# Late groups of the last convolution stage computed from the sum and difference of their two frequency blocks

**Trace summary.** How to read it: one execution, slowest core, us unless ns; L and a number is a source line. 1 busy time by engine, 2 the same in 40 slices (tenths; PEclk the granted TensorE clock), 3 DMA queues, 4 the chain that set the end, 5 groups by cost and what they waited for, 6 DMA issues and landing times.

```text
span 1367.3 us, 20872 instructions
## 1 busy us (share of the span) xinstructions
PE 1359.0 (99%) x7391; PEld 1140.3 (83%) x7391; DVE 1119.2 (82%) x1403; ACT 1123.4 (82%) x1507; POOL 179.6 (13%) x200
## 2 busy tenths in 40 slices
PE   9999999999999999999999999999999999999999
PEld 8988888888888888888888888888888888888887
DVE  6889899578778877887888878888888878887888
ACT  3678888367878877888888888888888888888887
POOL 4547888310000000000000000000000000000000
PEclk9999999999999999999999999999999999999999
DMA  8548996620000000000000000000000000000000
GB/s 266 177 128 255 281 296 213 193 72 30 22 32 8 32 24 9 8 8 1 8 8 9 0 8 8 8 8 1 8 8 8 4 5 9 8 8 0 8 9 15
DMA packets 53550, 75.41 MB, mean 55 GB/s; under 512 B 5317, under 2 KB 37547, under 8 KB 53467
## 3 DMA queue, kind: packets, MB, share of 16 engines
q1 hardware_dynamic: 52299, 73.45, 17.2%
q10 hardware_dynamic: 1104, 0.73, 0.2%
q0 software_dynamic: 64, 0.07, 0.0%
HBM read 54.93 MB, written 19.23 MB: 54 GB/s over the span
## 4 chain that ended last, share of the span: by engine, by line
PE 96%; DMA 1%; DVE 1%; ACT 1%; issue 1%; POOL 0%; SPq 0%; ACTq 0%
PE ps L207 13%; PE ps L222 13%; PE ps L208 13%; PE ps L223 13%; PE ps L209 13%; PE ps L224 13%; PE ps L830 5%; PE ps L869 4%; PE ps L845 3%; PE ps L922 3%; PE ps L853 2%; PE ps L838 2%; PE ps L813 1%; DVE stage L421 0%; DMA a_u<-pos_t 0%
## 5 line engine op out<-in xcount | busy, mean ns | idle before, releaser
L435 DVE TENSOR_TENSOR g_lo<-stage,g_hi 128x1024 fp32r<-128x1024 f32 (+2 forms) x196 | 234.8, 1198 | 161.2 <-ACT g_hi L330 160.7
L207 PE MATMUL ps<-x_hi,w_hi 128*128 128x512 f32 (+2 forms) x800 | 310.6, 388 | 0.0
L222 PE MATMUL ps<-g_hi,w_hi 128*128 128x512 f32 (+2 forms) x800 | 308.9, 386 | 0.4 <-DVE g_lo L431 0.3
L208 PE MATMUL ps<-x_hi,w_lo 128*128 128x512 f32 (+2 forms) x800 | 307.5, 384 | 0.0
L223 PE MATMUL ps<-g_hi,w_lo 128*128 128x512 f32 (+2 forms) x800 | 307.2, 384 | 0.0
L209 PE MATMUL ps<-x_lo,w_hi 128*128 128x512 f32 (+2 forms) x800 | 307.1, 384 | 0.0
L224 PE MATMUL ps<-g_lo,w_hi 128*128 128x512 f32 (+2 forms) x800 | 307.1, 384 | 0.0
L340 ACT ACTIVATE relu<-ps 128x1024 f32<-128x1024 f32 (+2 forms) x200 | 201.6, 1008 | 105.7 <-PE ps L209 103.1
L421 DVE SCALAR_TENSOR_TENSOR stage<-stage,alpha_sb 128x512 f32<-128x512 f32 (+2 forms) x400 | 276.2, 732 | 0.3
L373 ACT ACTIVATE stage<-ps,sign_sb 128x512 f32<-128x512 f32 (+2 forms) x400 | 250.6, 672 | 2.0 <-PE ps L209 0.7
L468 DVE TENSOR_TENSOR g_lo<-g,g_hi 128x1024 fp32r<-128x1024 f32 (+2 forms) x200 | 239.5, 1198 | 12.3 <-ACT g_hi L361 12.2
(11 more groups left out here) (67 smaller groups left out, 1255.8 us busy)
## 6 DMA issues: line engine op xcount, KB each, us to landing
g_dram<-work SPq DMA_DIRECT2D x48, 256.0 KB, 3.6
work<-dft_back SPq DMA_DIRECT2D x66, 128.0 KB, 4.0
gt<-g_dram SPq DMA_DIRECT2D x10, 784.0 KB
gt<-x_seq SPq DMA_DIRECT2D x32, 196.0 KB
work<-v_seq SPq DMA_DIRECT2D x32, 196.0 KB
work<-dft_forward SPq DMA_DIRECT2D x49, 128.0 KB, 4.0
x<-x_gate SPq DMA_DIRECT2D x16, 390.0 KB, 4.9
out_t<-x SPq DMA_DIRECT2D x23, 256.0 KB, 2.0
```

Of the source, the lines that this page charges most:

```text
L207: nc.tensor.matmul(into[:, c, :t], w_hi[k][:, at], x_hi[layer][:, :t], start=True, stop=False)
L208: nc.tensor.matmul(into[:, c, :t], w_lo[k][:, at], x_hi[layer][:, :t], start=False, stop=False)
L222: nc.tensor.matmul(acc[layer][:, :t], w_hi[k][:, at], hi[:, c], start=first, stop=False)
L435: nc.vector.tensor_tensor(lo[:, :, :t], g2[at][:, :, :t], hi[:, :, :t].bitcast(FP32), ALU.subtract).then_inc(g2_lo_ready, 1)
```

**Timings so far.**

| what | value |
|---|---|
| median of 3 runs | 1368.34 us |
| the profiled execution | 1369.42 us |
| its span in the profile | 1367.3 us |
| PE busy | 1359.0 us (99%) |
| PE weight loads busy | 1140.3 us (83%) |
| DVE busy | 1119.2 us (82%) |
| ACT busy | 1123.4 us (82%) |
| POOL busy | 179.6 us (13%) |
| last conv stage (PE ps L922) on the chain that ended last | 4% |
| TensorE clock granted | 1.00 throughout |

**Reference program.**

```python
def _attn_ref(x, v, pos_emb, w1, w2):
    h_filt = (np.maximum(pos_emb @ w1, 0.0) @ w2) * np.exp(-0.01 * pos)[:, None]
    u = x * v
    Uf = np.fft.rfft(u, n=2 * S, axis=1)
    Hf = np.fft.rfft(h_filt, n=2 * S, axis=0)
    y = np.fft.irfft(Uf * Hf[None, :, :], n=2 * S, axis=1)[:, :S, :]
    return x * y

def _moe_ref(x, w_in, w_out):
    r = np.maximum(x @ w_in, 0.0)
    return (r * r) @ w_out

def _moe2_ref(x, w_in, w_out, alpha):
    h = x @ w_in
    return (np.maximum(h, 0.0) + alpha * np.minimum(h, 0.0)) @ w_out
```

**Patch.** Groups 8 to 15, which are those that run after round 0, no longer multiply both frequency halves by a table of 98 columns each. GpSimd first forms the sum of the two halves (into a new buffer `folded`) and then their difference (in place of half 1). TensorE multiplies the sum by 49 columns of the table, which gives the even rows of the result, and the difference by the other 49 columns, which gives the odd rows. The tables, the order of frequencies in the stage ahead (`BANDS`) and the order of tokens on the host (`ROW_ORDER`) are permuted to match. Both output halves of a group, in all 16 groups, are now issued in one burst (`sum_group`); the steps at which bursts and gates stand in rounds 1 to 7 are changed. With `FOLDED = 8` the branches that fold in round 0, those on VectorE among them, have nothing to do.

```diff
-    SUM_AT = {(1, 1): 16, (1, 2): 17, (1, 6): 18, (1, 15): 19, (2, 2): 20, (2, 7): 21,
-              **{(i, 7 + 4 * n): 16 + 2 * i + n for i in range(3, STATIC + 1) for n in range(2)}}
-    GATE_AT = {(1, 1): 16, (1, 2): 17, (1, 8): 18, (2, 2): 19, (2, 4): 20, (2, 8): 21,
-               **{(i, 8 + 4 * n): 16 + 2 * i + n for i in range(3, STATIC + 1) for n in range(2)}}
+    SUM_AT = {(1, 1): 8, (1, 6): 9, (2, 2): 10, **{(i, 7): 8 + i for i in range(3, STATIC + 1)}}
+    GATE_AT = {(1, 1): 16, (1, 2): 17, (1, 8): 18, (1, 10): 19, (2, 4): 20, (2, 6): 21,
+               **{(i, 8 + 2 * n): 16 + 2 * i + n for i in range(3, STATIC + 1) for n in range(2)}}
...
         def round_0():
             for m in range(ROUND_0):
-                sum_half(pe, m)
+                if m % 2 == 0:
+                    sum_group(pe, m // 2)
...
         for n, at in enumerate(parts):
             pool.wait_ge(w3_hi_ready, 1)
             nc.gpsimd.tensor_tensor(w_lo[3][:, at], w_raw[3][:, at], w_hi[3][:, at].bitcast(FP32),
                                     ALU.subtract).then_inc(w3_lo_ready, 1)
+        for q in range(ROUND_0 // 2, GROUPS):
+            fold_sum(pool, nc.gpsimd, q)
+            fold_difference(pool, q)
...
+    def fold_sum(engine, operations, q):
+        b = BUFFER[q]
+        engine.wait_ge(gt_loaded[b], 16 * loads_of(q))
+        if 2 * q < ROUND_0:
...
+        elif q - 1 >= FOLDED:
+            engine.wait_ge(last_done, 2 * q)
+        operations.tensor_tensor(folded_bands(q)[0], gt_buffers[b][:R, 0], gt_buffers[b][:R, 1], ALU.add
+                                 ).then_inc(sum_folded, 1)
+
+    def fold_difference(pool, q):
+        pool.wait_ge(sum_folded, q - FOLDED + 1)
+        nc.gpsimd.tensor_tensor(folded_bands(q)[1], gt_buffers[BUFFER[q]][:R, 0], gt_buffers[BUFFER[q]][:R, 1],
+                                ALU.subtract).then_inc(difference_folded, 1)
+
+    def sum_group(pe, q):
         b = BUFFER[q]
         if q < EARLY_GROUPS:
...
+        elif q < FOLDED:
+            pe.wait_ge(gt_loaded[b], 16 * loads_of(q))
         else:
-            if blk == 0:
-                pe.wait_ge(gt_loaded[b], 16 * loads_of(q))
+            pe.wait_ge(sum_folded, q - FOLDED + 1)
+            pe.wait_ge(difference_folded, q - FOLDED + 1)
+        for h in (2 * q, 2 * q + 1):
+            if q < EARLY_GROUPS:
+                half_pass(h, 1).then_inc(last_done, 1)
+                continue
             pe.wait_ge(gated, h - 1)
             for n in range(GN):
                 for half in range(2):
-                    last = by_channel_halves(h, half, n, half == 0, half == 1)
-        last.then_inc(last_done, 1)
+                    if q < FOLDED:
+                        last = by_channel_halves(h, gt_buffers[b][:R, half], idft98_sb[:R, half, :R], n, 0,
+                                                 half == 0, half == 1)
+                    else:
+                        at = slice(HALF_R * half, HALF_R * (half + 1))
+                        last = by_channel_halves(h, folded_bands(q)[half], idft98_sb[:R, 0, at], n, HALF_R * half,
+                                                 True, True)
+            last.then_inc(last_done, 1)
```

More of the change, by code:

```diff
@@ L22 @@
 EARLY_GROUPS = 3
+FOLDED = 8
+HALF_R = R // 2
+ROW_ORDER = np.concatenate([np.arange(0, R, 2), np.arange(1, R, 2)])
+BANDS = np.concatenate([np.arange(HALF_R), R + np.arange(HALF_R)])
 def wait(engine, semaphore, value):
@@ L62, in feed_forward @@
     STATIC = 7
-    SUM_AT = {(1, 1): 16, (1, 2): 17, (1, 6): 18, (1, 15): 19, (2, 2): 20, (2, 7): 21,
-              **{(i, 7 + 4 * n): 16 + 2 * i + n for i in range(3, STATIC + 1) for n in range(2)}}
-    GATE_AT = {(1, 1): 16, (1, 2): 17, (1, 8): 18, (2, 2): 19, (2, 4): 20, (2, 8): 21,
-               **{(i, 8 + 4 * n): 16 + 2 * i + n for i in range(3, STATIC + 1) for n in range(2)}}
-    assert sorted(SUM_AT.values()) == sorted(GATE_AT.values()) == list(range(ROUND_0, HALVES))
+    SUM_AT = {(1, 1): 8, (1, 6): 9, (2, 2): 10, **{(i, 7): 8 + i for i in range(3, STATIC + 1)}}
+    GATE_AT = {(1, 1): 16, (1, 2): 17, (1, 8): 18, (1, 10): 19, (2, 4): 20, (2, 6): 21,
+               **{(i, 8 + 2 * n): 16 + 2 * i + n for i in range(3, STATIC + 1) for n in range(2)}}
+    assert sorted(SUM_AT.values()) == list(range(ROUND_0 // 2, GROUPS))
+    assert sorted(GATE_AT.values()) == list(range(ROUND_0, HALVES))
     DRAIN = PAIRS * (NT - 1) - 1
@@ L83, in feed_forward @@
     acc = [ps[:, 4 + k, :] for k in range(2)]
-    first_pass, sum_half, gate_half, load_group, load_first_half, last_done, gated, w_hi_ready, w_lo_ready, alpha_loaded = last_stage
+    first_pass, sum_group, fold_sum, fold_difference, gate_half, load_group, load_first_half, last_done, gated, w_hi_ready, w_lo_ready, alpha_loaded = last_stage
     PIECES = 24
@@ L175, in square_by_act, with late_part @@
         return s in (0, 8, 12) and not (s == 0 and short_behind(i))
-    def late_half(at, i, s):
+    def late_part(at, i, s):
         return [at[i, s]] if isinstance(i, int) and (i, s) in at else []
@@ L256, in one_round @@
                         second_product(1, (s - LAG - 3) // 2 % PAIRS, pair_width(l2)).then_inc(g2_used, 1)
-                for m in late_half(SUM_AT, i, s):
-                    sum_half(pe, m)
+                for q in late_part(SUM_AT, i, s):
+                    sum_group(pe, q)
         def round_0():
             for m in range(ROUND_0):
-                sum_half(pe, m)
+                if m % 2 == 0:
+                    sum_group(pe, m // 2)
                 second, first = m - 6, (m - 3) // 2 if m <= 5 else m - 4
@@ L367, in one_round @@
                     if within(l2):
+                        if short_behind(i) and s == 3:
+                            act.wait_ge(last_done, ROUND_0)
                         wait(act, g2_ready, 2 * (l2 - 1))
@@ L384, in gpsimd_program @@
     def gpsimd_program(pool):
-        pool.wait_ge(w_out2_loaded, 16)
-        pool.wait_ge(sign_ready, 1)
         parts = [slice(c, c + 4 * P) for c in range(0, F, 4 * P)]
         for n, at in enumerate(parts):
+            if n == 0:
+                if 2 * FOLDED < ROUND_0:
+                    fold_difference(pool, FOLDED)
+                pool.wait_ge(w_out2_loaded, 16)
+                pool.wait_ge(sign_ready, 1)
             w = w_raw[3][:, at].rearrange("p (c d) -> p c d", d=P)
@@ L391, in gpsimd_program @@
                                     ALU.mult).then_inc(w_signed, 1)
+            if FOLDED + n + 1 < ROUND_0 // 2:
+                fold_difference(pool, FOLDED + n + 1)
         for n, at in enumerate(parts):
@@ L452, in one_round @@
                         gate_half(dve, s // 2 + 4)
-                    for m in late_half(GATE_AT, i, s):
+                    for m in late_part(GATE_AT, i, s):
                         gate_half(dve, m)
@@ L478, in one_round @@
                         for m in range(PAIRS + 4, ROUND_0):
+                            if m == ROUND_0 - 2:
+                                for q in range(FOLDED, ROUND_0 // 2)[4:]:
+                                    fold_sum(dve, nc.vector, q)
                             gate_half(dve, m)
+                    if isinstance(i, int) and i == 0 and s % 4 == 1:
+                        for q in range(FOLDED, ROUND_0 // 2)[s // 4:s // 4 + 1]:
+                            fold_sum(dve, nc.vector, q)
         dve.wait_ge(alpha_loaded, 16)
@@ L621, in long_convolution @@
     last_done, gated = sem("last_done"), sem("gated")
+    sum_folded, difference_folded = sem("sum_folded"), sem("difference_folded")
+    folded_0 = mem["w_raw"][2][:R].rearrange("p (b n w) -> p b n w", b=2, n=GN)
+    folded_1 = mem["folded"][:R]
     QUARTER = S // 4
@@ L917, in half_bank, with by_channel_halves @@
         return 2 + h if h < 2 * EARLY_GROUPS else 6 + h % 2
-    def by_channel_halves(h, half, n, start, stop):
-        q, blk = h // 2, h % 2
+    def by_channel_halves(h, data, table, n, first, start, stop):
+        columns, blk = table.shape[-1], h % 2
         for part in range(2):
-            last = nc.tensor.matmul(ps[HALF[part], half_bank(h), P * n:P * n + R],
-                                    gt_buffers[BUFFER[q]][:R, half, n, blk * P + N1 * part:blk * P + N1 * (part + 1)],
-                                    idft98_sb[:R, half, :R], start=start, stop=stop, tile_position=(0, N1 * part))
+            last = nc.tensor.matmul(ps[HALF[part], half_bank(h), P * n + first:P * n + first + columns],
+                                    data[:, n, blk * P + N1 * part:blk * P + N1 * (part + 1)], table,
+                                    start=start, stop=stop, tile_position=(0, N1 * part))
         return last
@@ L929, in half_pass @@
         for n in residues:
-            last = by_channel_halves(h, half, n, half == 0 and n == 0, half == 1 and n == GN - 1)
+            last = by_channel_halves(h, gt_buffers[BUFFER[h // 2]][:R, half], idft98_sb[:R, half, :R], n, 0,
```

(42 more changed lines are left out.)

**Outcome.** Slower: a run takes 0.67% more time than it did.

The changed kernel takes 1377.94 us (median, 1377.37 to 1378.14), the kernel before beside it 1368.53 us: a ratio of 1.0067, 95% interval 1.005 to 1.0085. It is slower by 9.4 us, and I had forecast 7 us faster.

The account below looks back on a forecast made before the run. TensorE, busy in 99% of the span, was taken to bound the kernel where the change acts. The terms -8 - 3 - 1 + 5 = -7 us gave 1361.3 us, with a range of 1356.5 to 1366.5.

Parts of the forecast that it names:

- streaming 49 columns for 98: TensorE, 16 late halves: 10.6 us saved if the pace halves, about 6 if weight loads hold it; 8 taken.
- fewer switches between kinds of matmul: TensorE: eight fewer switches in rounds 1 to 7 save 3 us; some eight fewer in round 0, counted 1 us.
- one wait for the first fold: TensorE at group 8: sum and difference on GpSimd take 5.1 us, so a wait of 5 us lies fully on the path.
- later folds have 9 us and more, and are hidden: GpSimd's folds after that of group 8: 9 us and more of time each, so no cost in the sum.
- the split of the last weights: GpSimd, ahead of the fold of group 8: said to end at 282.5, while TensorE wanted the group at 282.60.
- Round 0: TensorE: some eight fewer switches, but a burst waits inside itself for the preceding half's gate; 1 us gain counted.

**Why the prediction was wrong.**

The forecast was 1361.3 us, 7 us faster; the change made the kernel 9.4 us slower (1377.94 for 1368.53). The sum had these terms: 8 us gained by streaming 49 columns for 98, 4 us by fewer switches between kinds of matmul (3 in rounds 1 to 7, 1 in round 0), 5 us lost in one wait for the first fold, and nothing for the later folds, which were to be hidden.

**The main cause: the folds run on GpSimd.** With the same folds on VectorE and everything else kept, the changed kernel fell from 1377.94 to 1368.38 us. These 9.6 us are as much as the whole loss, though VectorE is 82% busy and GpSimd 16%. The exchange ends two things at once: GpSimd holds VectorE up, which then starves TensorE, and GpSimd needs 5.6 us for the first fold, for which TensorE waits, where VectorE needs 2.6.

**The step that failed is "later folds have 9 us and more, and are hidden".** I asked only if a fold is ready in time, not whom it disturbs. While GpSimd runs an operation that reads SBUF, VectorE's operations with two SBUF inputs stand still: two that take 0.88 us took 5.18 beside a fold of 5.21. Put into the kernel before with nobody waiting for them, sixteen such operations cost 9.5 us (1378.64 for 1369.12; 7.8 us between two traces without a lower clock, 6.2 us of it TensorE's waits for VectorE's parts). Fills by GpSimd, which read nothing, cost nothing (1369.25 for 1368.81), though at 0.95 us each they are also shorter than the 2.4 us of a fold's operation. The 9.5 us are not the share in the changed kernel, where the folds meet VectorE at other moments: there TensorE waits 5.2 us for VectorE's parts, and with the bursts kept and nothing folded it still waits 1.5 us.

A sign of it stood in the trace of before, in a row that I did not use. There GpSimd signs weights from 262.17 to 266.77, and VectorE has:

```profile
266.18 1.15 DVE L468 TENSOR_TENSOR g_lo<-g,g_hi 128x512 fp32r<-128x512 f32 x1 [1.82 <-ACT g_hi L361]
267.99 0.69 DVE L450 TENSOR_TENSOR g<-relu 128x512 f32<-128x512 f32 x1 [0.67 <-ACT relu L340]
```

The same size takes 1.15 us beside GpSimd and 0.69 alone; the excess is 0.46 us, and 0.59 us were left of GpSimd's work. Another of that size, at 263.12 in the middle of the same work, took only 0.76 us, so the row was a hint and no proof.

**The clock was not in the sum.** During the wait of 5.1 us for the first fold, and again behind one of 2.5 us for VectorE's part, TensorE's clock fell to 0.50. With the first wait filled by matmuls nobody needs, the clock stayed at 1.00 and the stretch from group 8 to group 11 took 104.15 us for 108.25: 4.1 us in one pair of traces. The medians, 1375.81 for 1377.94, are too close for their noise to show it.

**The wait for the first fold was sized right and half wrongly explained.** Forecast 5 us, measured 5.1. I blamed the split of the last weights, which stands ahead of the fold on GpSimd. With the fold put first nothing changed (1377.81 us): the data of the group land at 284.7, when the split is nearly done. The fold itself was forecast at 5.1 us and took 5.6, its second operation 3.21 for 2.40, held up beside VectorE.

**Round 0 had the wrong sign.** I counted 1 us gained by bursts there. TensorE reached round 1 3.2 us later: the second half of a burst waits for the gate of the group before, five times and 2.9 us together. With single halves in round 0 it came 4.0 us earlier, and the kernel took 1376.36 us, most of it being lost again behind. Bursts without any folding cost 3.2 us (1372.31 for 1369.12).

**The gain was nearly right.** Each group costs TensorE 2.20 us for 3.38, 1.18 us less: 9.4 us for eight, where I had 11. The switches give the 3 us of the forecast; streaming gives about 6.5, where I took 8, since the pace fell from 42 to 29 ns an instruction and not to 21: half the columns saved 30% of the time. In the Trainium skill, TensorE: Matmul & The Clock Gate, the section Wait — 56ns, not 53.3ns? gives a floor of about 25 ns between matmuls however few columns; no run here shows whether that floor or the weight loads set the 29 ns.

The sum as measured, from the changed kernel's traces: -9.4 (eight groups) + 3.2 (round 0) + 5.0 (wait for group 8) + 4.1 (clock) + 5.2 (TensorE's waits for VectorE's parts in rounds 1 and 2) = +8.1 of the 8.8 us between the two spans. The last 0.7 us was not traced, and the terms are not independent: the first wait contains what VectorE costs the fold (0.8 us), the clock's 4.1 contains 0.3 us of the waits, and its second fall stands behind one of them. Against the forecast the misses are of like size: 5.2, 4.1 and 4.2 us (round 0), and 1.6 us of the gain.

Folding only where VectorE has room is a gain: groups 11 to 15 alone, in rounds 3 to 7, gave 1364.53 us with the folds on GpSimd and 1363.17 us on VectorE, 0.41% under the kernel before. Folding groups 9 and 10 on VectorE as well gave 1365.45.

**What to carry to other kernels.**

An idle engine is not free to use: before work goes to GpSimd, look in the trace at what VectorE's operations with two SBUF inputs take beside GpSimd's, and count them as held up until GpSimd's running operation ends. Work that costs 5.6 us of GpSimd may be cheaper on the busier VectorE at 2.6 us. A new wait on TensorE can cost more than its length: behind the one of 5.1 us the clock was halved for 6.8 us. And a saving per piece that is sure in the steady rounds is best taken only there, leaving out the pieces at the start, where every engine is on the path.

**What the runs showed of the hardware.**

- VectorE operations with two SBUF inputs stop while GpSimd's `tensor_tensor` runs (0.88 us became 5.18), those of `scalar_tensor_tensor` as well as of `tensor_tensor`; those with one input in PSUM keep their time (0.41 and 0.57 us), and GpSimd's fills disturb nobody (1.23 us for 1.22). GpSimd, when it comes second, is delayed too: 3.2 to 3.3 us for 2.40.
- Between two GpSimd operations 0.07 us apart one held-up VectorE operation got through, and the next was held up again. In the kernel before with folds nobody needs, VectorE's ended at 325.27 and 327.82 behind GpSimd's 324.99 and 327.53; in the changed kernel at 343.67 and 346.99 behind 343.12 and 345.91 (2.89 us for 0.68, then 3.40 for 1.22).
- The length of a wait alone did not tell whether TensorE's clock falls to 0.50. It fell with idle waits of 5.1 and then 2.5 us (changed kernel), behind one of 2.7 us with 40 us at 1.00 ahead of it (group 8 unfolded) and behind one of 1.8 us (all folds on VectorE). It stayed at 1.00 behind one of 2.9 us (folds nobody needs) and one of 2.5 us (the first wait filled). What decides it was not tested.
- Float32 matmuls in two column halves of the array start every 42 ns with 98 columns and every 29 ns with 49.
